# Two unused fillings move the SBUF addresses of a three-pass fp32r FFT + MLP kernel

### What does this kernel compute?

```python
def _attn_ref(x):                      # x: (4, 3008, 256) float32
    X = np.fft.fft(x, axis=1)
    X = np.fft.fft(X, axis=2)
    return X.real.astype(np.float32)

def _moe_ref(x, w_in, w_out):          # x: (12032, 256); w_in (256, 2048); w_out (2048, 256)
    h = x @ w_in
    g = h * (1.0 / (1.0 + np.exp(-h)))
    return (g @ w_out).astype(np.float32)
```

### Which lines change?

SBUF tensors lie one after the other in the order of their allocation. An unused tensor of 480 floats (1,920 bytes) per partition is put ahead of `e_hi`, and the one behind `wo_lo`, of which 16 floats are used, grows from 32 to 384 floats (128 to 1,536 bytes). By the change's own description the stationary operands then begin at 1280 and the streamed buffers at 768 bytes modulo 2048. Taking the two sizes off again, they began at 1408 and 1536 before. The large buffers are multiples of 2048 bytes, so all streamed buffers share one remainder. No instruction is added, removed or moved.

```diff
         dft47 = sb("dft47", [ROWS0, 6, ROWS1])
         dft64 = sb("dft64", [P, 2, P])
+
+        sb("fill", [P, 480])
         e_hi, e_lo = sb("e_hi", [P, FF], f32r), sb("e_lo", [P, FF], f32r)
         o_hi, o_lo = sb("o_hi", [P, FF], f32r), sb("o_lo", [P, FF], f32r)
         wo_hi, wo_lo = sb("wo_hi", [P, FB, DIM], f32r), sb("wo_lo", [P, FB, DIM], f32r)
-
-        e_mid = sb("e_mid", [P, 2 * FB])[:, 0:FB]
+        e_mid = sb("e_mid", [P, 24 * FB])[:, 0:FB]
```

### What did one profiled run look like?

One profiled execution on the slowest core, in us unless ns is written; L12 is line 12 of the kernel. 1 busy time (PEld: TensorE's weight loads), 2 busy tenths in 40 slices (PEclk: granted clock), 3 DMA queues, 4 the chain that ended last, 5 costly groups with the idle time before them and its releaser, 6 DMA issues.

```text
span 879.2 us, 11289 instructions
## 1 busy us (share of the span) xinstructions
PE 866.0 (99%) x3912; PEld 703.5 (80%) x3912; DVE 435.5 (50%) x660; ACT 435.5 (50%) x474; POOL 558.9 (64%) x321
## 2 busy tenths in 40 slices
PE   6999999999999999999999999999999999999998
PEld 6578878778888887878888887877888888888886
DVE  5375444444554554445545544544545545445452
ACT  2474454454454455445455455455454455545443
POOL 1169878745657996955555897874556556555553
PEclk9999999999999999999999999999999999999999
DMA  9751130030015112012004212003000101000001
GB/s 261 218 144 47 37 93 1 14 106 25 1 52 128 37 30 81 1 40 81 25 0 137 60 37 89 5 0 120 25 1 33 52 0 46 1 1 22 27 1 48
DMA packets 27410, 46.66 MB, mean 53 GB/s; under 512 B 4900, under 2 KB 15880, under 8 KB 27364
## 3 DMA queue, kind: packets, MB, share of 16 engines
q1 hardware_dynamic: 27365, 46.01, 17.6%
HBM read 27.34 MB, written 18.66 MB: 52 GB/s over the span
## 4 chain that ended last, share of the span: by engine, by line
PE 95%; DVE 2%; DMA 2%; issue 1%; ACT 0%; SPq 0%; DVEq 0%; ACTq 0%
PE acc L486 20%; PE acc L484 20%; PE acc L490 20%; PE ring L453 10%; PE ring L454 10%; PE ring L455 10%; PE ring L415 2%; PE ring L448 2%; PE acc L504 1%; PE ring L430 1%; PE ring L431 1%; DMA u_mid<-mid_rows 1%; DMA dft<-dft_t 1%; DVE wo_lo L692 0%; DVE base L707 0%
## 5 line engine op out<-in xcount | busy, mean ns | idle before, releaser
L359 POOL TENSOR_TENSOR g_lo<-g,g_hi 128x1024 fp32r<-128x1024 f32 (+1 forms) x192 | 454.8, 2369 | 284.4 <-ACT g_hi L609 284.3
L607 ACT ACTIVATE g<-h 128x1024 f32<-128x1024 f32 (+1 forms) x192 | 200.4, 1044 | 396.5 <-DVE h L712 396.3
L707 DVE SCALAR_TENSOR_TENSOR base<-u_mid,e_mid,ring 128x512 f32<-128x512 f32 (+1 forms) x192 | 141.4, 736 | 334.0 <-PE ring L455 330.2
L484 PE MATMUL acc<-g_hi,wo_hi 128*128 128x512 f32 (+1 forms) x768 | 299.7, 390 | 0.0
L486 PE MATMUL acc<-g_hi,wo_lo 128*128 128x512 f32 (+1 forms) x768 | 299.7, 390 | 0.0
L490 PE MATMUL acc<-g_lo,wo_hi 128*128 128x512 f32 (+1 forms) x768 | 299.6, 390 | 0.0
L609 ACT ACTIVATE g_hi<-h 128x1024 fp32r<-128x1024 f32 (+1 forms) x192 | 197.1, 1027 | 0.0
L484 PEld LDWEIGHTS acc<-g_hi,wo_hi 128*128 128x128 f32 x768 | 144.5, 188 | 30.9
L486 PEld LDWEIGHTS acc<-g_hi,wo_lo 128*128 128x128 f32 x768 | 144.5, 188 | 30.9
L490 PEld LDWEIGHTS acc<-g_lo,wo_hi 128*128 128x128 f32 x768 | 144.5, 188 | 30.8
L711 DVE TENSOR_TENSOR h<-base,ring 128x512 f32<-128x512 f32 (+1 forms) x192 | 130.2, 678 | 19.4
(11 more groups left out here) (50 smaller groups left out, 469.9 us busy)
## 6 DMA issues: line engine op xcount, KB each, us to landing
xin<-x_dev SPq DMA_DIRECT2D x28, 384.0 KB, 5.2
out_t<-out_sb SPq DMA_DIRECT2D x32, 256.0 KB, 2.3
a_in<-a_scr SPq DMA_DIRECT2D x48, 128.0 KB, 2.3
a_scr<-a_out SPq DMA_DIRECT2D x12, 384.0 KB, 3.2
out_t<-out_sb SPq DMA_DIRECT2D x16, 241.0 KB, 3.4
win<-w_in SPq DMA_DIRECT2D x4, 512.0 KB, 7.5
wout<-w_out SPq DMA_DIRECT2D x2, 1024.0 KB, 8.1
u_mid<-mid_rows SPq DMA_DIRECT2D x8, 256.0 KB, 4.0
```

The costliest lines, as they stand in the source:

```text
L359: nc.gpsimd.tensor_tensor(g_lo[r % LAG][:, :, 0:WIDTH[j]], g[:, r % 2, :, 0:WIDTH[j]], g_hi[r % LAG][:, :, 0:WIDTH[j]].bitcast(f32), ALU.s ...
L484: nc.tensor.matmul(acc[:, a, 0:WIDTH[j]], wo_hi[:, f, w], g_hi[r % LAG][:, s, 0:WIDTH[j]], start=f == 0, stop=False)
L607: nc.scalar.activation(g[:, r % 2, :, 0:WIDTH[j]], h[:, r % 2, :, 0:WIDTH[j]], ACT.Silu)
L707: nc.vector.scalar_tensor_tensor(base[:, r % 2, w], u_mid[j][:, :], e_mid[:, f:f + 1], ring[:, half, 0, w], ALU.mult, ALU.add).then_inc(ba ...
```

### What were the times without the change?

| what | before |
|---|---|
| time of the profiled execution, us | 880.99 |
| its span, us | 879.2 |
| PE busy, us (share of the span) | 866.0 (99%) |
| PEld (weight loads) busy, us | 703.5 (80%) |
| VectorE, ScalarE, GpSimd busy, us | 435.5, 435.5, 558.9 |
| granted TensorE clock, all 40 slices | 9 or more tenths |
| share of the 16 DMA engines' span, main queue | 17.6% |
| PE idle waits in all | 6.8 us for the first table, 2.4 us for VectorE |

### Did it help?

Change in run time: -1.5%.

The kernel takes 867.74 us after the change (median of 4 runs, 867.31 to 868.1), against 881.06 us of the kernel before, run beside it. The ratio is 0.9849, with a 95% interval of 0.9832 to 0.9866: 13.3 us less. The profiled execution has a span of 866.2 us, 13.0 us less than before.

A forecast was written before the change was run, and what follows sets the result against it. TensorE was taken to bound the kernel, with a chain 95% PE. About half of a 9 us gain on the 512-column matmuls was counted, -4.5 us, giving 876.5 us, range 864 to 886 us.

The forecast's parts named there:

- TensorE bounds the kernel, and only the pitch can move the time: Whole kernel: the chain of waits is 95% PE and only operand places change, so only the matmuls' pitch moves the time.
- Some 20 ns of each matmul lie above its columns: All matmuls: pitch 233 and 220 ns against 213 and 201 ns, some 68 us excess, perhaps partly an address-dependent collision.
- The 240 ns matmuls fall to the others: 512-column matmuls: those of 240 ns drop to the others, mean 233 to about 229, 2304 x 4 ns = 9 us.
- half of the gain is counted: 512-column units: 240 ns matmuls at no fixed place speak against a clash of two fixed addresses, so -4.5 us.
- 482 columns were left out of the sum: 482-column matmuls: pitch 220 ns, 1152 of them, 253 us of the span; the gain counted only the 2304 wide ones.
- more meetings: 512-column matmuls: loads and streams meet more often, all take 240 ns, 16 us, 897 us; likelier 886 us; slower 0.22.
- no effect: Whole kernel: addresses don't matter, 881 us, nearly as likely as a gain; within 0.2% 0.32.

### Why was the prediction wrong?

The main cause: in the kernel before, the buffers that TensorE streams stand 128 bytes, modulo 256, from the weight slices that it loads, and that makes each 512-column matmul cost 232.5 ns from start to start instead of 226.7. The change makes the distance 0 modulo 256; 128 units of 18 such matmuls take 4.080 instead of 4.185 us each, 13.4 us, against 13.3 us measured. Three kernels with a distance of 128 modulo 256 took 880.7 to 881.1 us and three with 0 took 867.7 to 868.1 us, whichever start was moved to get there. With the second layer's streams moved by 128 bytes alone (and `base`, `h` and `g` with them), the kernel took 874.13 us, and in its trace the first layer's matmuls cost 232 ns and the last nine of the second layer's 227 ns.

Point by point:

- **TensorE bounds the kernel, and only the pitch can move the time.** Right. The chain is 96% PE after the change, the granted clock is full in both, and the busy times of VectorE, ScalarE and GpSimd moved by 0.8 us at most.
- **Some 20 ns of each matmul lie above its columns, and an address-dependent collision of loads and streams may be a part.** Right in kind: moving only addresses took 5.8 of the 19.2 ns (232.5 - 213.3) off a 512-column matmul. What is left is 13.4 ns there and 19 ns at 482 columns; no distance tried took any of that off.
- **The 240 ns matmuls fall to the others, so the mean goes from 233 to 229, 4 ns each, 9 us.** This term was mis-sized, and in two ways. Its premise doesn't give 9 us: in the trace of the kernel before, 17% of the steps between 512-column matmuls take 237 ns or more and the others 230.9 ns in mean, so that the first falling to the others takes 1.6 ns off the mean, 3.6 us over 2304 matmuls; that 9 us stood nearer to what was measured is luck. And the matmuls between those of 240 were not free of the cost: they too fell to 226 or 227 ns, which is 5.8 ns in the mean of all 2304 matmuls, 13.4 us.
- **Since the 240 ns matmuls don't return at the same place of a unit, a plain clash of two fixed addresses is unlikely, and half of the gain is counted.** This step failed, and it cost as much as the size of the term: it made 4.5 us out of 9. The slices lie 512 bytes apart and the streams 2048, so each matmul of a unit has the same distance modulo 256, and a clash by that distance marks no place in the unit. The pattern had its own period: two thirds of the 240 ns steps come seven matmuls after the last, while a unit has 18. So a pattern that ignores the place in the unit was no evidence against such a clash. What makes the period of seven isn't known.
- **482 columns were left out of the sum.** Right for this change, though no reason was given: a unit takes 3.96 us before and after. It would have been wrong at a distance of 64, where such a unit took 4.00 us.
- **The ways to the other side: more meetings, 886 to 897 us, or no effect, 881 us.** Neither came. The second was the time of half of the change alone: with the filling ahead of the weights alone the kernel took 880.85 us, since that leaves the distance at 128.

The forecast of 876.5 us had a gain of 4.6 us where 13.3 us were measured. The whole term of 9 us would have given 872 us, so no sum of the forecast reached the measured 867.7 us; the range, 864 to 886 us, held it because it went down to 864 us without a sum.

A page of the Trainium skill bears on the first two points. "SBUF — State Buffer", section "Who interferes with whom", has TensorE read through two independent ports, one for the moving operand and one for the weight loads, and says that "PE and ACT never wait on anyone". As for the other engines, the trace of the kernel before agrees: the pitch is 232.3 to 232.5 ns whether VectorE, ScalarE or GpSimd is busy or idle beside it. As for the two ports, the runs differ: addresses alone moved the pitch from 232.5 to 226.7 ns. The measurement decides: independent ports, as the page has them, don't make the pitch independent of where the two operands lie.

### What carries over to other kernels?

Where TensorE is the chain and each matmul comes with a weight load of its own, look at the steps from start to start before all else: an uneven step (228 to 241 ns here for one shape) with no wait behind it can be a cost that moves with the addresses, and its floor need not be the least step that the trace shows. Then put a filling between the stationary and the streamed buffers and try a distance of 0 modulo 256 bytes; here it gave 1.5% at no cost in instructions, while moving both together gave nothing. Only fp32r matmuls of 512 and 482 columns were tried, and only distances of 0, 64 and 128 modulo 256. Count the distance from the slice that is loaded, and test it on each width in use, as 64 bytes cost something at 482 columns where 128 did not.

### What did the runs show of the hardware?

- The pitch of a 512-column fp32r matmul with its own 128x128 weight load depends on the distance between slice and stream modulo 256: 226.7 ns at 0, 229 at 64, 232.5 at 128. At 482 columns it is 220, 222 and 220 ns.
- The weight load's own record stays at 188 to 190 ns in all of them. Whether the stream or the load gives way to the other isn't seen in these traces, nor which part of the memory they meet in; the name collision is an inference from the distance.
- The cost outlives its cause: with only the first layer's streams at a distance of 128, three matmuls of the second layer behind them still cost 231.6 ns in mean. Why was not tried.
- Even at its best, the pitch is 13 ns above one column per cycle at 2.4 GHz (213.3 ns). The Trainium skill, "TensorE: Matmul & The Clock Gate", section "Back-to-back issue gap", has N / 2.4 + 2.5 ns for the gap of an isolated matmul, an estimate of 216 ns at 512 columns. The matmuls here, fp32r values with a load for each, are not isolated and lie 11 ns above it, at 226.7 ns. For a stream of pairs of weight load and matmul, as here, the same section has about 131 ns at 512 columns; the trace doesn't agree with that.
